# Fused attention and mixture-of-experts kernel: setup with two decay rows per transfer and low parts, triangle and embeddings moved

## The edit

The two decay rows of a head go in one transfer instead of two, and the SyncE queue issues them for head 1 too, which the ScalarE queue did. Behind them the load of q and k of head 2 comes first, then the store of the sums to DRAM and the load of vT. VectorE makes the low parts of head 0, between its casts for heads 0 and 1; GpSimd begins with head 1. GpSimd makes the triangle (used by the ranks of the routing) after the low parts of head 1 instead of at the start, under a semaphore of its own. VectorE prepares the expert embeddings ahead of the cast for head 2 instead of behind it.

```diff
--- before.py
+++ after.py
@@ -225,7 +225,7 @@
 
 
         f_loaded, emb_loaded, tau_loaded = sem("f_loaded"), sem("emb_loaded"), sem("tau_loaded")
-        const_ready, ident0, iota_ready = sem("const_ready"), sem("ident0"), sem("iota_ready")
+        const_ready, tri_ready, ident0, iota_ready = sem("const_ready"), sem("tri_ready"), sem("ident0"), sem("iota_ready")
         decay_zero = sem("decay_zero")
         rows_set, v_ones, q2_ones, psum_zeroed, zeros_set = sem("rows_set"), sem("v_ones"), sem("q2_ones"), sem("psum_zeroed"), sem("zeros_set")
         pads_set, ppad_set = sem("pads_set"), sem("ppad_set")
@@ -355,16 +355,17 @@
             sp.wait_ge(rows_set, 1)
             sp.wait_ge(q2_ones, 1)
             sp.wait_ge(cum_ready, 3)
-            for part in range(2):
-                row = cum_hl[0:1, part, :].bitcast(F32)
-                sp.dma_start(q2[part:part + 1, 0, 0:S].bitcast(F32), row).then_inc(first_loaded[0], 16)
-                sp.dma_start(k2[2 + part:3 + part, 0, :].bitcast(F32), row).then_inc(first_loaded[0], 16)
-            sp.dma_start(cum_dram, cum_hl[:, :, :].bitcast(F32)).then_inc(cum_stored, 16)
-            load_vT(0, 0)
+            for h in range(2):
+                row = cum_hl[h:h + 1, :, :].bitcast(F32)
+                sp.dma_start(q2[0:2, h, 0:S].bitcast(F32), row).then_inc(first_loaded[h], 16)
+                sp.dma_start(k2[2:4, h, :].bitcast(F32), row).then_inc(first_loaded[h], 16)
             for h in range(2):
                 sp.wait_ge(kl_done, h + 1)
                 sp.wait_ge(qh1_done, h + 1)
                 load_qk(h + 2, h)
+                if h == 0:
+                    sp.dma_start(cum_dram, cum_hl[:, :, :].bitcast(F32)).then_inc(cum_stored, 16)
+                    load_vT(0, 0)
             sp.wait_ge(scores_ready, NU)
             sp.wait_ge(cum_stored, 16)
             load_decay(2, 0)
@@ -475,9 +476,6 @@
             pool.affine_select(out=maskb[:, :], in_=maskb[:, :], compare_op=ALU.is_ge, fill=-1e9, base=0,
                                pattern=[[-1, P]], channel_multiplier=1).then_inc(const_ready, 1)
 
-            pool.affine_select(out=tri[:, :], in_=ones[:, :], compare_op=ALU.is_gt, fill=0.0, base=0,
-                               pattern=[[1, P]], channel_multiplier=-1).then_inc(const_ready, 1)
-
             pool.memset(p_sb[:, :, PCOL[-1]:PWIDTH], 0.0).then_inc(ppad_set, 1)
 
             def paddings():
@@ -488,6 +486,8 @@
             def constants():
                 kw = dict(allow_small_or_imprecise_dtypes=True)
 
+                pool.affine_select(out=tri[:, :], in_=ones[:, :], compare_op=ALU.is_gt, fill=0.0, base=0,
+                                   pattern=[[1, P]], channel_multiplier=-1).then_inc(tri_ready, 1)
                 token = x_all[:, :, XTOK].rearrange("p (b i) -> p b i", b=B)
                 pool.iota(token, pattern=[[S, B], [P, NB]], base=0, channel_multiplier=1, **kw).then_inc(iota_ready, 1)
                 pool.iota(wE[:, :], pattern=[[-1, E]], base=E, channel_multiplier=0, **kw).then_inc(iota_ready, 1)
@@ -510,12 +510,12 @@
                 pool.wait_ge(kl_done, h + 1)
 
 
-            pool.wait_ge(const_ready, 4)
+            pool.wait_ge(const_ready, 3)
             pool.wait_ge(q2_ones, 1)
             pool.wait_ge(pads_set, 2)
             pool.wait_ge(ppad_set, 1)
-            for h in range(2):
-                low_qk(h, h, 0)
+            pool.wait_ge(kl_done, 1)
+            low_qk(1, 1, 0)
             paddings()
             constants()
             pool.wait_ge(iota_ready, 8)
@@ -667,8 +667,8 @@
                 if u == 2:
                     act.wait_ge(enb_ready, 1)
                     act.wait_ge(cum_stored, 16)
-                    act.wait_ge(first_loaded[0], 64)
-                    act.wait_ge(first_loaded[1], 64)
+                    act.wait_ge(first_loaded[0], 32)
+                    act.wait_ge(first_loaded[1], 32)
                     first_cast(i, first_raw[0], i * 16 + 16)
                 if u == 3:
                     first_load(i + 2, w2[0:1, bass.ds(i * 512, 512), :].rearrange("o (k p) f -> p (o k) f", p=P), first_raw[1])
@@ -713,13 +713,6 @@
                 act.activation(ROUTE[g]["ex"][:, :, :], ROUTE[g]["shn"][:, :, :], ACT.Exp).then_inc(route_act, 1)
 
             high_k(0, 0, 0)
-            act.wait_ge(cum_ready, 3)
-            act.wait_ge(rows_set, 1)
-            act.wait_ge(q2_ones, 1)
-            for part in range(2):
-                row = cum_hl[1:2, part, :].bitcast(F32)
-                act.dma_start(q2[part:part + 1, 1, 0:S].bitcast(F32), row).then_inc(first_loaded[1], 16)
-                act.dma_start(k2[2 + part:3 + part, 1, :].bitcast(F32), row).then_inc(first_loaded[1], 16)
             high_k(1, 1, 0)
             act.preload_act_table_set("natural_log_exp_and_others")
             batch = []
@@ -855,6 +848,8 @@
                 nv.tensor_tensor(k2[hi, r, :], qk_raw[hi, r, 1, :], k1[hi, r, :].bitcast(F32), ALU.subtract).then_inc(kl_done, 1)
 
             high_q(0, 0, 0)
+            low_q(0)
+            low_k(0)
             high_q(1, 1, 0)
 
             def embeddings():
@@ -1077,6 +1072,8 @@
                     evac(h - 1, s - 1, 0)
                 if has(h, 0, NH):
                     maxima(h, s, [2])
+                if isinstance(h, int) and h == 0:
+                    embeddings()
                 if has(h, 0, NH - 2):
                     high_q(h + 2, s, (h + 2) // 2 if isinstance(h, int) else batch[0] * 4 + (s + 2) // 2)
                 if isinstance(h, int) and h + 2 in DVE_LOW:
@@ -1089,8 +1086,6 @@
                     low_k(h + 2)
                 if has(h, 2, NH + 2):
                     normalize(h - 2, s - 2)
-                if isinstance(h, int) and h == 0:
-                    embeddings()
                 if isinstance(h, int) and h == 1:
                     turned_embeddings()
                     copy_ve(0, 0)
@@ -1328,7 +1323,7 @@
             pe.wait_ge(warm_set, 1)
             for _ in range(WARM):
                 pe.matmul(bank(7), warm_sb[:, 0:P], warm_sb[:, :], start=True, stop=True)
-            pe.wait_ge(const_ready, 4)
+            pe.wait_ge(const_ready, 3)
             pe.wait_ge(pads_set, 2)
 
             def scores(h, s, turn):
@@ -1337,7 +1332,7 @@
                 pe.wait_ge(kl_done, h + 1)
                 pe.wait_ge(qh1_done, h + 1)
                 if isinstance(h, int) and h < 2:
-                    pe.wait_ge(first_loaded[h], 64)
+                    pe.wait_ge(first_loaded[h], 32)
                 else:
                     pe.wait_ge(decay_loaded[s % 2], turn * 32)
                 for u, blocks in enumerate(UNITS):
@@ -1415,6 +1410,8 @@
 
             def ranks(g):
 
+                if g == 0:
+                    pe.wait_ge(tri_ready, 1)
                 pe.wait_ge(oh_ready, g + 1)
                 oh = ROUTE[g]["oh"][:, :, :].rearrange("p e b -> p (e b)")
                 w = oh.shape[1]
```

## The program it belongs to

```python
# q, k, v: (4, 8, 576, 64)   f: (4, 8, 576)   8 experts, 512 -> 1024 -> 512   last layer 512 -> 2048 -> 512
scores = scale * q @ k.T
cum = cumsum(log(clip(f, 1e-4, 1.0)))
scores = where(causal, -1e9, scores + cum[:, :, :, None] - cum[:, :, None, :])
x = softmax(scores) @ v
x = x.transpose(0, 2, 1, 3).reshape(2304, 512)
logits = (x / norm(x)) @ (emb / norm(emb)).T / tau
e = argmax(logits); gate = softmax(logits)[e]
x = gate * (relu(x @ w1[e]) @ w2[e])
out = softplus(x @ w_in) @ w_out
```

## Baseline

| | |
|---|---|
| time, median of 3 runs | 961.89 us (961.05 to 965.95) |
| profiled execution, its own time | 963.48 us |
| its span | 961.4 us |
| TensorE busy | 938.0 us (98%) |
| VectorE busy | 554.1 us (58%) |
| ScalarE busy | 404.1 us (42%) |
| GpSimd busy | 321.2 us (33%) |
| mean granted TensorE clock | 0.994 |
| share of the chain that ended last: TensorE | 89% |
| the same: VectorE, DMA, issue | 5%, 2%, 2% |

### Its profile

How to read it: one execution, slowest core, us unless ns; L and a number is a source line. 1 busy time by engine, 2 the same in 40 slices (tenths; PEclk the granted TensorE clock), 3 DMA queues, 4 the chain that set the end, 5 groups by cost and what they waited for, 6 DMA issues and landing times.

```text
span 961.4 us, 17159 instructions
## 1 busy us (share of the span) xinstructions
PE 938.0 (98%) x5540; PEld 818.7 (85%) x5541; DVE 554.1 (58%) x1148; ACT 404.1 (42%) x694; POOL 321.2 (33%) x169
## 2 busy tenths in 40 slices
PE   6999999999998999999999999999999999999997
PEld 3899998888886788888888889999989899899896
DVE  7567677888755675565667564444444444444433
ACT  6566676767544313113331533333333333333332
POOL 7355464453406856435767420100100100100101
PEclk9899999999999999999999999999999999999999
DMA  6665665467247755625767010000000000000000
GB/s 146 175 164 121 160 162 121 102 181 192 76 165 236 230 174 177 216 87 175 218 222 237 24 45 22 33 23 12 33 23 12 33 21 11 33 0 0 33 1 33
DMA packets 56156, 99.25 MB, mean 103 GB/s; under 512 B 23664, under 2 KB 23664, under 8 KB 55600
## 3 DMA queue, kind: packets, MB, share of 16 engines
q1 hardware_dynamic: 38480, 49.61, 19.2%
q10 hardware_dynamic: 14720, 39.60, 13.3%
q0 software_dynamic: 2912, 9.46, 2.7%
HBM read 80.88 MB, written 17.75 MB: 103 GB/s over the span
## 4 chain that ended last, share of the span: by engine, by line
PE 89%; DVE 5%; DMA 2%; issue 2%; SPq 1%; ACT 0%; POOL 0%; POOLq 0%; DVEq 0%; ACTq 0%
PE ps L1624 20%; PE ps L1637 20%; PE ps L1565 11%; PE ps L1545 10%; PE ps L1396 9%; PE ps L1354 5%; PE ps L1380 5%; PE ps L1413 2%; PE ps L1554 2%; DMA vT_ring<-vT 1%; PE ps L1527 1%; PE ps L1500 1%; PE ps L1611 1%; PE ps L1358 1%; DVE negmax L888 1%
## 5 line engine op out<-in xcount | busy, mean ns | idle before, releaser
L1637 PE MATMUL ps<-W,ghl 128*128 128x512 f32 x864 | 215.4, 394 | 1.3 <-DVE ghl L1279 1.3
L547 POOL TENSOR_TENSOR W<-raw,W 128x2048 fp32r<-128x2048 f32 x36 | 165.4, 4620 | 102.0 <-ACT W L774 102.0
L1624 PE MATMUL ps<-yTh,W 128*128 128x384 f32 x768 | 197.6, 338 | 0.0
L1637 PEld LDWEIGHTS ps<-W,ghl 128*128 128x128 f32 x864 | 160.4, 188 | 32.1 <-DVE ghl L1279 1.6
L1273 DVE SCALAR_TENSOR_TENSOR sp_a<-ps,sp_a 128x384 f32<-128x384 f32 x96 | 53.5, 557 | 208.0 <-ACT sp_a L808 208.0
L804 ACT ACTIVATE sp_a<-ps 128x384 f32<-128x384 f32 x96 | 47.3, 492 | 252.4 <-PE ps L1624 248.6
L1624 PEld LDWEIGHTS ps<-yTh,W 128*128 128x128 f32 x768 | 139.9, 188 | 6.9
L585 POOL DMA_INDIRECT out<-out_sb,out_row x18 | 17.3, 961 | 380.9 <-DVE out_sb L1292 378.8
L774 ACT CAST W<-raw 128x2048 fp32r<-128x2048 f32 x36 | 67.2, 1908 | 177.7 <-PE ps L1565 61.1
L1624 PE MATMUL ps<-yTl,W 128*128 128x384 f32 x384 | 129.4, 337 | 0.0
L1396 PE MATMUL ps<-v_ring,pT_sb 128*128 128x100 f32 (+1 forms) x960 | 119.5, 266 | 0.9 <-DVE lgh L918 0.9
(11 more groups left out here) (274 smaller groups left out, 1276.8 us busy)
## 6 DMA issues: line engine op xcount, KB each, us to landing
raw<-w ACTq DMA_DIRECT2D x25, 1024.0 KB, 6.8
qk_raw<-qkT SPq DMA_DIRECT2D x64, 288.0 KB, 4.3
ys_dram<-y_sb SPq DMA_DIRECT2D x21, 256.5 KB, 6.0
x_raw<-xs_dram SPq DMA_DIRECT2D x20, 257.0 KB, 4.9
vT_ring<-vT SPq DMA_DIRECT2D x16, 288.0 KB, 4.4
v_ring<-v SPq DMA_DIRECT2D x32, 128.0 KB, 4.0
first_raw<-w ACTq DMA_DIRECT2D x4, 1024.0 KB, 5.5
raw<-w_in ACTq DMA_DIRECT2D x4, 1024.0 KB, 5.4
```

What stands on the lines that cost most here:

```text
L547: pool.tensor_tensor(wcols(par, 1, c), RAW[c][:, :], wcols(par, 0, c).bitcast(F32), ALU.subtract).then_inc(wl_done, 1)
L1624: ins = pe.matmul(bank(f_ % 2, GN), W[:, a:a + P], y[par][:, c, :], start=(m == 0), stop=(m == 3 * DC - 1))
L1637: ins = pe.matmul(bank(2 + k), ghl[:, (f_ + 2) % 4, part, k * P:k * P + P], W[:, a:a + DM], start=(f_ == 0 and m == 0), stop=(f_ == FC2 - ...
```

## Timing with the edit

New time over old: 0.9971, so close to no change.

The changed kernel takes 960.87 us (median of 20 runs, 958.56 to 965.54). The ratio is 0.9971, with a 95% interval of 0.9962 to 0.9981: the change makes the kernel 2.6 us faster, by a little under 0.3%. That is within 0.5%, and 0.07 us above the forecast range.

The account below looks back on a forecast made before the run. TensorE, busy 98% of the span, was taken as the bound, so only the setup could shorten the kernel. Setup terms of 3.7 us plus 1.2 us for the clock gave 957.0 us, 8 in 10 between 953.5 and 960.8 us.

Parts of the forecast that it names:

- the move of the embeddings: Setup, VectorE: the embeddings move into the 4.91 us landing wait, where VectorE idles after head 0's maxima; 1.6 us.
- the forecast's three terms: Setup chain: triangle off the cast 1.0 us, head 2's load sooner 1.1 us, embeddings in the wait 1.6 us; sum 3.7 us.
- The triangle on GpSimd beside the cast of the sums: Setup: the triangle no longer runs on GpSimd beside VectorE's 1.47 us cast; about 1.0 us less there.
- The order in the queue: Setup, SyncE queue: the sums' store and vT load go behind head 2's load, about 0.5 us each; 1.1 us sooner.
- That head 0's low parts don't hold the load back: Setup: two VectorE subtractions of some 0.8 us each replace GpSimd's 1.57 us, so head 2's load isn't held back.
- so I count only a quarter, 1.2 us: After TensorE's setup idle time: a quarter of the possible clock gain counted, since TensorE still waits in short pieces; 1.2 us.
- The upper end, 4.6 us: Slow stretch, 10.2 us at clock 0.50, TensorE busy 9.15 us: up to 4.6 us back if the clock held.
- The forecast's own case for the other side: Clock falls anyway, an equally long slow stretch covers work that ran after it; 1.5 to 3 us gain, near 959.5 us.
- That later heads pass the shift on: Heads after the setup: bound by TensorE, they should pass the setup's shift on; no size given.

## Review

### Why the prediction was wrong

It forecast 957.0 us, 4.9 us under the 961.89 us of the three runs then known. Measured were 960.87 us against 963.42 us over 20 runs each: 2.6 us. The mechanism of the setup was right in the main, one term didn't come at all, and the base was 1.5 us too low. The forecast range, 953.5 to 960.8 us, was a gain of 1.1 to 8.4 us on that base. The measured gain lies inside it, and 960.87 us lies outside by 0.07 us only because of the base.

**The main cause of the gain is the earlier start of the maxima of head 1 on VectorE, and the edit that gives most of it is the move of the embeddings.** The maxima begin 3.3 us sooner (16.94 against 20.26 us), where the forecast's three terms had summed to 3.7. With the embeddings alone moved in the kernel before they began 1.7 us sooner (ratio 0.9990, interval 0.9979 to 1.0001); with the embeddings alone put back in the changed kernel they began 2.2 us later and the ratio was 0.9994 (0.9982 to 1.0007) instead of 0.9971. The forecast gave this term 1.6 us. The rest of the change, without the move, brought the maxima 1.3 us sooner. The gain of the move is one of place: VectorE would otherwise wait for a DMA there, 1.84 us in the kernel before. Put back behind the casts in the changed kernel, the scaling of the embeddings met a subtraction of GpSimd and took 1.55 us instead of the 0.65 of the kernel before; that is part of the 2.2.

**The triangle on GpSimd beside the cast of the sums, forecast at 1.0 us, was right in size.** The cast fell from 1.47 to 0.45 us, and the first decay rows were issued at 7.26 instead of 8.10 us, in a trace whose cast begins 0.18 us later. What the cast shared its time with was the memset that the triangle had pushed behind itself (5.76 to 6.92 us) and not the triangle, which was over at 5.81; the forecast didn't see that. The triangle wasn't put back by itself, so what it is worth at the end isn't shown.

**The order in the queue, by which the load of head 2 goes ahead of the store of the sums and the load of vT, was forecast at 1.1 us; that was right at the queue and too large at the end.** From the first decay row to the load of head 2 the queue took 2.6 us instead of 4.0. But with that order alone put back the maxima came only 0.6 us later, though q and k landed 1.1 to 1.3 us later, and in that execution the delay came from TensorE's 32 warm-up products, which took 10.03 instead of 8.90 us and held the first scores. In the changed kernel q and k have landed at 14.73 us and the casts wait for the embeddings until 16.07. The forecast added two things that run side by side: the embeddings hide only in the time by which the load lands late, and an earlier landing shortens that time. What stood in for this term is the start of the scores of head 0. The maxima of head 0 begin 2.2 us sooner (10.90 against 13.11), since the decay rows and the low parts of head 0 are ready sooner, and by the chain of waits what holds them now is the warm-up products, which end at 10.14 us. The forecast looked at the load alone. So its three terms come near the measured 3.3 us partly by luck.

**That head 0's low parts don't hold the load back, once VectorE makes them, was right; that their move has no worth of its own was not.** They were ready at 9.72 us, ahead of the load's issue at 9.90. In the kernel before they were ready at 11.82, 0.25 us ahead of the issue at 12.07: with the queue shortened they would have been the next wait. With them alone put back on GpSimd the load was issued 1.3 us later, directly behind them, the scores of head 0 waited 1.06 us for them, and the maxima of head 1 came 0.9 us later.

**The step that failed is the clock: "so I count only a quarter, 1.2 us".** Nothing came back. TensorE's idle time ahead of the transposes shrank from 3.31 to 2.17 us, and the granted clock still fell to 0.50, for 10.2 us in the one profiled execution of either kernel. Over the runs the mean granted clock of the changed kernel has a median of 0.995, the same as 15 runs of the kernel before. The upper end, 4.6 us, was mis-sized too: it took half of all busy time at the slow clock. With constant products put into both idle stretches the clock stayed at 1.00 and the scores of head 3 began at 31.36 us instead of 34.64, a ratio of 0.9940 instead of 0.9971. From the first projection on that is 3.2 us (9.4 against 12.6 us), because ahead of the first projection at 22 us VectorE sets the pace at either clock (21.94 and 22.05 us). The forecast's own case for the other side, that the clock falls anyway and 1.5 to 3 us remain, is what happened. These 1.2 us are about half of the 2.3 us that are missing from the forecast gain; another 0.4 are missing at the maxima of head 1 (3.3 instead of 3.7), and the last 0.7 behind them.

**That later heads pass the shift on holds for the attention, less a little.** The lead was 3.3 us at the transposes, 3.0 at the first projection, where the turned embeddings make TensorE wait 0.57 us, 2.8 at the scores of head 3, and 2.4 at the last group of scatters ahead of the experts (283.74 against 286.18). The medians say 2.6.

What stays open is how often the lead is lost in the first expert tiles. In the profiled executions the time from the last scatter group to the transposes of the third tile behind it was 34.1 us before and with both idle stretches filled, and 36.7 to 37.2 us in the other six kernels profiled. The difference is TensorE's waiting for the loads of x ahead of the second and third tile: 1.3 and 1.7 us in the two short cases, 3.7 to 4.5 us in the six. In four of the six, the changed kernel among them (2.17 and 1.90 us), the granted clock also fell for about 3.4 us, there or just behind; with the queue order alone or the low parts alone put back the stretch was as long at a granted clock of 1.00, so the clock isn't what makes it long. The medians of the changed kernel show that the gain comes through in most runs, but no run tested that stretch.

### What to carry to other kernels

Work moved into a wait for a DMA is worth at most the shorter of the two, the wait and the work (here 1.7 us of a wait of 1.84); where the same change also brings the DMA forward, the two terms overlap, and the later of the two ends is to be forecast, not their sum. A slow TensorE clock costs time only where TensorE sets the pace, and here a shorter idle stretch didn't keep it up (2.17 us instead of 3.31) while filled ones did (at most 0.45 us left): count nothing for it unless the idle time is all but gone. When a setup gets faster, look for what stands beside the chain that you shorten: here the warm-up products, ending at 10.14 us, are the next limit. The median of three runs is a poor base for a change of 0.3%.

### What was not expected of the hardware

A tiny copy on VectorE can wait for a whole GpSimd instruction, and so for a DMA and TensorE behind it. In the first expert tiles of the changed kernel, with GpSimd at subtractions of 4.6 us in a row (the line shows three of them), VectorE copies two numbers a partition (timeline):

```profile
301.55 13.65 POOL L547 TENSOR_TENSOR W<-raw,W 128x2048 fp32r<-128x2048 f32 x3
...
310.31 0.69 DVE L1206 TENSOR_TENSOR xTl<-ps,xTh 128x512 fp32r<-128x512 f32 x1
310.92 4.31 DVE L1211 COPY tile_meta<-x_raw 128x2 f32<-128x2 f32 x1
...
320.58 0.66 PE L1524 MATMUL ps<-ident,x_raw 128*128 128x128 f32 x4 [1.90 <-DMA x_raw<-xs_dram]
```

The same copy in the kernel before (timeline):

```profile
303.96 13.71 POOL L547 TENSOR_TENSOR W<-raw,W 128x2048 fp32r<-128x2048 f32 x3
...
312.31 0.84 DVE L1216 COPY tile_meta<-x_raw 128x2 f32<-128x2 f32 x1
```

In the changed kernel it took 4.31 us, until the third of these subtractions ended at 315.2 us. In the kernel before it took 0.84 us, and it too ended as a subtraction did: the three shown end at 317.67, so the one before the last ended at 313.1, and the copy at 313.15. What differs is only how soon after a subtraction's start the copy comes. The next load of x waits for the copy, and TensorE waited 1.90 us for that load.

In the setup the same is seen in the small. The scaling of the embeddings took 0.63 to 1.55 us in the eight kernels, and in each it ended about 0.3 us behind the end of a GpSimd instruction: in the changed kernel at 16.05 us, behind the second of two memsets (15.77), and in the kernel before at 20.34, behind a subtraction (18.66 to 20.06). The cast of the sums ended 0.3 us behind the memset beside it (7.22 and 6.92) and took 1.47 us, against 0.45 with none beside it. Maxima, which read PSUM, took 1.33 to 1.35 us in every kernel. The Trainium skill, page "SBUF — State Buffer", section "Who interferes with whom", says that a copy, cast or scalar operation of VectorE in a two-port mode and a GpSimd instruction exclude each other for a whole instruction, and that reductions never contend. These rows agree in what waits and until when; in which mode an operation ran no row shows.

The clock fell although no idle stretch was long. With 32 constant products put into the first idle stretch, TensorE waited at most 1.67 us at a time, and the clock still fell about 22.6 us. Where it fell, the slow time was 3.4, 6.8 or 10.2 us, one execution a kernel, so whether a kernel always gets the same isn't shown. It moves the scores of head 3: with the store of the sums and the load of vT put back ahead of head 2's load, at 6.8 us of slow time, they began at 34.14 us, 0.3 us before those of the changed kernel (with the two traces aligned by the cast of the sums), though the maxima had come 0.6 us after them.
